# Small transposes of one row half grouped together, between the score products of an attention kernel

### What does this kernel compute?

```python
# attention: q, k, v are [4, 8, 1152, 64], float32
q_pool = q.reshape(B, H, S // 2, 2, D).mean(axis=3)
scores = scale * np.matmul(q_pool, k.transpose(0, 1, 3, 2))
attn = softmax(scores)                      # along the last axis
attn_out = np.matmul(attn, v)
# then two feed-forward layers on [2304, 512], d_ff = 2048
x = x @ w_in;  x = (x * np.cos(x)) @ w_out
h = x @ w_in2; y = np.where(h > 0, h, np.exp(np.minimum(h, 0)) - 1) @ w_out2
```

### What does the change do?

In the four slots of a pair that are not the mix slot, the transposes of probs and of the inputs that stood at four places between the scores now stand at two: the lower row half of both, then the upper row half of both. The products of the scores keep their number and shape; they now stand in three unbroken parts around the two groups, and two of them change places with a neighbour. The mix slot, the waits and the copies on the other engines are unchanged.

```diff
                     if turned:
                         turn_rest(n, 0)
+                    for e in prep:
+                        turn_input(e, 0)
                     if scored:
                         if i == 0:
...
                             score(p, i, 1, 1, 1)
+                            score(p, i, 1, 1, 2)
+                            score(p, i, 0, 1, 0)
                         else:
                             score(p, i, 1, 1, 2)
                             score(p, i, 0, 1, 1)
                             score(p, i, 1, 2, 0)
-                    for e in prep:
-                        turn_input(e, 0)
-                    if scored:
-                        if i == 0:
-                            score(p, i, 1, 1, 2)
-                            score(p, i, 0, 1, 0)
-                        else:
+                            score(p, i, 0, 1, 2)
                             score(p, i, 1, 2, 1)
-                            score(p, i, 0, 1, 2)
                     if turned:
                         turn_rest(n, 1)
+                    for e in prep:
+                        turn_input(e, 1)
                     if scored:
                         if i == 0:
                             pe.wait_ge(shared_bank_left, p * FULL + 1)
                             score(p, i, 1, 0, 0)
                             score(p, i, 0, 1, 1)
-                        else:
-                            score(p, i, 1, 2, 2)
-                            score(p, i, 0, 0, 0)
-                            pe.wait_ge(shared_bank_left, p * FULL + i + 1)
-                            score(p, i, 1, 0, 0)
-                    for e in prep:
-                        turn_input(e, 1)
-                    if scored:
-                        if i == 0:
                             score(p, i, 1, 0, 1)
                             score(p, i, 0, 1, 2).then_inc(scores_made[0], 1)
                             score(p, i, 1, 0, 2).then_inc(scores_made[1], 1)
                         else:
+                            score(p, i, 0, 0, 0)
+                            score(p, i, 1, 2, 2)
+                            pe.wait_ge(shared_bank_left, p * FULL + i + 1)
+                            score(p, i, 1, 0, 0)
                             score(p, i, 0, 0, 1)
                             score(p, i, 1, 0, 1)
```

### Where does the old version spend its time?

How to read it: one execution, slowest core, us unless ns; L and a number is a source line. 1 busy time by engine, 2 the same in 40 slices (tenths; PEclk the granted TensorE clock), 3 DMA queues, 4 the chain that set the end, 5 groups by cost and what they waited for, 6 DMA issues and landing times.

```text
span 1271.7 us, 26523 instructions
## 1 busy us (share of the span) xinstructions
PE 1243.2 (98%) x10104; PEld 1110.5 (87%) x10104; DVE 816.9 (64%) x1653; ACT 641.8 (50%) x1201; POOL 506.1 (40%) x576
## 2 busy tenths in 40 slices
PE   7999999999999989999999999998999999999998
PEld 6777777777778679999999999998999999999997
DVE  4788888888887779867776777773343434343433
ACT  3777777777777655434343443445432323232322
POOL 4677787787877356211111111126611111111110
PEclk7899999999999999999999999998999999999999
DMA  4333223322332023000000000013300000000000
GB/s 97 85 74 99 58 60 93 109 57 58 73 80 58 16 76 99 18 1 0 0 0 0 0 0 1 1 29 113 100 26 1 25 0 25 0 25 0 13 13 26
DMA packets 85920, 51.12 MB, mean 40 GB/s; under 512 B 40513, under 2 KB 75329, under 8 KB 85825
## 3 DMA queue, kind: packets, MB, share of 16 engines
q1 hardware_dynamic: 85824, 49.82, 14.9%
HBM read 45.09 MB, written 4.72 MB: 39 GB/s over the span
## 4 chain that ended last, share of the span: by engine, by line
PE 56%; DVE 4%; POOL 2%; ACT 2%; issue 1%; DMA 0%; ACTq 0%; SPq 0%; DVEq 0%; POOLq 0%
PE y_ps L1043 28%; PE h_ps L1020 28%; DVE act_out L1207 1%; POOL arg L997 1%; DVE act_out L1200 1%; POOL w_in_late_lo L982 1%; DVE act_out L1214 1%; POOL w_out_late_lo L982 0%; DVE act_out L1222 0%; DVE arg L1189 0%; ACT act_out L1110 0%; ACT g_hi L1127 0%; DVE x_lo L1182 0%; DMA stage<-in_moe_w_in_dram 0%; ACT x_hi L1164 0%
## 5 line engine op out<-in xcount | busy, mean ns | idle before, releaser
L1127 ACT ACTIVATE g_hi<-act_out 128x384 fp32r<-128x384 f32 x192 | 100.8, 525 | 252.7 <-DVE act_out L1222 214.3
L360 POOL TENSOR_SCALAR probs<-probs,exp_inv 128x1152 f32<-128x1152 f32 x144 | 175.2, 1228 | 101.7 <-DVE exp_inv L732 101.7
L1194 DVE TENSOR_SCALAR arg<-h_ps 128x384 f32<-128x384 f32 x96 | 53.5, 557 | 234.6 <-PE h_ps L1020 234.4
L672 ACT ACTIVATE probs<-probs,neg_max 128x1152 f32<-128x1152 f32 x144 | 181.2, 1259 | 30.2 <-DVE probs L742 30.1
L1020 PE MATMUL h_ps<-x_hi,w_in_late_lo 128*128 128x384 f32 x576 | 193.6, 336 | 0.0
L1020 PE MATMUL h_ps<-x_hi,w_in_late_hi 128*128 128x384 f32 x576 | 193.5, 336 | 0.0
L1020 PE MATMUL h_ps<-x_lo,w_in_late_hi 128*128 128x384 f32 x576 | 193.3, 336 | 0.0
L742 DVE TENSOR_SCALAR_CACHE_REDUCE probs<-score_ps 128x1152 f32<-128x1152 f32 x128 | 168.7, 1355 | 31.8 <-PE score_ps L417 31.8
L997 POOL TENSOR_SCALAR arg<-arg 128x384 f32<-128x384 f32 x96 | 63.0, 656 | 294.0 <-DVE arg L1189 294.0
L997 POOL TENSOR_SCALAR act_out<-act_out 128x384 f32<-128x384 f32 x96 | 51.0, 532 | 316.8 <-ACT act_out L1119 316.8
L435 PEld LDWEIGHTS ring_ps<-ident,probs 64*128 64x128 f32 x2592 | 124.1, 140 | 35.4 <-POOL probs L360 16.0
(11 more groups left out here) (101 smaller groups left out, 2912.2 us busy)
## 6 DMA issues: line engine op xcount, KB each, us to landing
k_raw<-in_k_dram SPq DMA_DIRECT2D x32, 288.0 KB, 4.3
v_raw<-in_v_dram SPq DMA_DIRECT2D x32, 288.0 KB, 3.1
q_raw<-in_q_dram SPq DMA_DIRECT2D x32, 256.0 KB, 3.7
stage<-in_moe_w_in_dram SPq DMA_DIRECT2D x32, 256.0 KB, 3.1
stage<-in_moe_w_out_dram SPq DMA_DIRECT2D x32, 256.0 KB, 2.7
out_dram<-stage SPq DMA_DIRECT2D x12, 192.0 KB, 2.1
out_dram<-stage SPq DMA_DIRECT2D x12, 128.0 KB, 2.3
q_raw<-in_q_dram SPq DMA_DIRECT2D x32, 32.0 KB, 3.6
```

The source lines that it names most:

```text
L360: nc.gpsimd.tensor_scalar(probs[:, r, hd, :], probs[:, r, hd, :], exp_inv[:, r, hd:hd + 1], 1.0, ALU.mult, ALU.mult).then_inc(probs_made, 1)
L672: nc.scalar.activation(probs[:, r, hd, :], probs[:, r, hd, :], ACT.Exp, bias=neg_max[:, r, hd:hd + 1], scale=-1.0, accum_out=exp_sum[:, r, ...
L1127: nc.scalar.activation(g_hi[:, j % HR, :], act_out[:, j % HR, :], ACT.Copy)\
```

### How fast was the old version?

| what | value |
|---|---|
| median of 3 runs | 1273.86 us (1271.64 to 1275.11) |
| profiled execution, own time | 1273.52 us |
| its span | 1271.7 us |
| TensorE matmul busy | 1243.2 us, 98% |
| TensorE weight loads busy | 1110.5 us, 87% |
| VectorE busy | 816.9 us, 64% |
| ScalarE busy | 641.8 us, 50% |
| GpSimd busy | 506.1 us, 40% |
| transposes of probs, L435 | 2592, mean 228 ns |
| score products, L417 | 1440, mean 366 to 395 ns |

### What did the forecast say?

The prediction took TensorE to set the pace and summed 0.15 (bank wait) + 0.1 (five in a row) - 0.15 (fewer interruptions) = +0.10 us per slot, over 60 slots 6 us: 1280 us, range 1268 to 1292 us.

### Faster or slower?

Slower: a run takes 1.2% more time than it did.

The change made the kernel slower. The changed kernel took 1289.59 us (median of 4 runs, 1286.94 to 1290.23), against 1274.48 us for the kernel before in the same comparison (1271.64 to 1275.34). The ratio is 1.012, with a 95% interval from 1.0103 to 1.0138; the difference of the medians is 15.1 us, or 1.2%.

The account below looks back on a forecast made before the run.

Parts of the forecast that it names:

- TensorE sets the pace in the attention, and the loss goes straight into the end: In the attention TensorE is busy 50.00 of 50 us; whatever the 2.3 us stretch gains or loses reaches the end.
- The forward input transposes will wait for their bank: In each slot, input transposes moved forward wait for VectorE to empty the first big transposes' bank: 0.15 us lost.
- Five transposes in a row cost 0.1 us: In each slot, five transposes in a row hold back the other half's product roughly 0.1 us more than three.
- fewer interruptions give back 0.15 us: In each slot, two of four turns to small transposes go, at about 0.1 us each; 0.15 us credited.
- The upper transposes come too late for the copies behind them: At the stretch's far end, upper transposes of probs come later, leaving little slack for the bank-freeing copy; no size given.
- The strongest way to the other side: Bank wait hides behind queued products, fewer interruptions save 0.12 us per slot: 1267 us; chance 0.25 for faster by over 0.3%.

### Why was the prediction right in direction and wrong in size?

**The main cause.** The change put the lower transposes of the next pair's inputs ahead of three score products (five in the first slot), but they write a PSUM bank that VectorE (ScalarE in the first slot) is still emptying. In three slots of four they could not start earlier than before: 1.07 us after the slot's first score product, against 1.08 us. In the first slot they started at 1.00 us instead of 1.29 us, and waited as well. TensorE's stream stood at this wait, and so did the products behind it, of both row halves: in the fourth slot the next product of the upper half started 0.52 us later than before (at 1.08 us and not at 0.56 us). Moving these lower transposes alone cost as much as the whole change, 1292.1 against 1273.2 us (ratio 1.0149, 1.0131 to 1.0166). With both groups kept whole and the lower one put back behind those products, the kernel took 1275.6 us (ratio 1.0016, 1.0006 to 1.0025). With the copy out of that bank cut to a quarter (the short copy in what follows), the time from the first to the last product of probs times v was 398.6 us in the changed order and 397.0 us in the order before; with the full copy it was 415.6 and 400.7 us.

**TensorE sets the pace in the attention, and the loss goes straight into the end: right for the loss, too simple for the pace.** The stretch from the first score product to probs times v grew from 2.95 to 3.25 us in the fourth slot, and probs times v, behind it, kept its 406 ns per product. But although TensorE was busy 50.00 of 50 us before, ScalarE's copy of the small transposes of probs (VectorE's in the first slot) stood on the path too: in the first, third and fourth slots of all seven kernels traced, the big transposes of head 1 started 0.14 to 0.15 us after the end of this copy.

**The forward input transposes will wait for their bank: right; the wait of 0.15 us: too small.** This is the step that failed. The prediction let the transposes want to start at 219.28 and the bank come free at about 219.43. It took the end of the copy at half of the 1.29 us of two copies, where the copy alone takes 0.69 us and ends at 219.42, and it left almost nothing for the way from there to the first transpose. This way took 0.15 us in each of the three kernels whose input transposes waited for the whole copy (in the changed kernel from 228.15 to 228.30). With both, the bank would have been free for them at 219.57, 0.29 us after 219.28; the input transposes stood 0.27 us longer than with the short copy. The cost of the wait was larger still, since the upper half stood longer than the transposes did: cutting the copy short took 3.25 - 2.91 = 0.34 us off the stretch of the changed order and 2.95 - 2.93 = 0.02 us off that of the order before. The wait that the change brought thus cost 0.32 us in the fourth slot, and not 0.15 us.

**Five transposes in a row cost 0.1 us, and fewer interruptions give back 0.15 us: neither was seen in the stretch.** With the short copy the stretch is 2.91 us in the changed order and 2.93 us in the order before. With the upper transposes alone grouped it is 221.66 - 218.71 = 2.95 us, as before, and the kernel took 1274.1 against 1273.2 us (ratio 1.0007, 0.9997 to 1.0016). The two terms together took 0.05 us off the prediction's sum, where 0.02 us are all that these slots show. But a stretch that ends on ScalarE's copy can hide a gain or a loss among the scores: with the short copy the last score product of the fourth slot started 2.19 us after the first in the changed order and 1.97 us in the order before. In the second slot, which has no big transposes of head 1, the stretch was 2.30 against 2.13 us (means of 13 pairs). Whether that is the group's own cost or what is left of the wait, these runs don't tell.

**The sum.** In place of 0.15 + 0.10 - 0.15 = 0.10 us it was 0.32 us for the wait and -0.02 us for the grouping, 0.30 us in the fourth slot. So of the 0.20 us that the sum lacked, 0.17 were the wait and 0.03 the credit for grouping. Times 60 slots the predicted 0.10 us made 6 us. The measured 15.1 us are 0.25 us per slot, since the slots are not alike. As means of 13 pairs, the stretch grew by 0.11, 0.36, 0.31 and 0.31 us from the first slot to the fourth (and the second slot's began 0.06 us sooner). The first lost the least: there ScalarE empties the bank of the input transposes, in 0.59 us where VectorE takes 0.69 us. The measured time lies near the end of the predicted range of 1268 to 1292 us; the width of the range took it in, and not the sum.

**The upper transposes come too late for the copies behind them: this happened.** The prediction named it and put nothing for it in the sum. There was no slack at all: the big transposes started 0.15 us after the copy's end before (220.65 and 220.80) and 0.14 us after (229.70 and 229.84). The copy started 0.30 us later because the wait for the other bank had put back the upper transposes that it takes. It is the path by which the wait reached the end of the stretch, and no cost of its own: with the short copy in the changed order the copy started 1.73 us after the slot's first product, against 1.77 us in the kernel before.

**The strongest way to the other side was a bank wait hidden behind queued products.** It was not hidden. At the wait nothing was queued ahead of it that lasted long enough: the lower half's last product had made room for the transposes of probs by 227.91, and the upper half's, started at about 227.55, was over by about 227.8 if it took the 0.23 us that such a product took before (218.83 to the next one at 219.06). The bank came free at 228.15 and the first transpose behind the wait started at 228.30. A later place in the stream does hide the wait: with both groups whole and the lower one three products later, the stretch was 2.95 us again.

**What stays open.** The kernel with both groups whole and the lower one late is still 2.4 us slower than the kernel before. In its first slot the stretch was 233.67 - 230.34 = 3.33 us, against 3.19 us before, which over 15 pairs would make 2.1 us; why that slot lost was not tried. The kernel with the lower transposes alone moved took 1292.1 us and the whole change 1289.6 us, each in its own comparison, and the intervals of the two ratios overlap; whether the rest of the change gave something back is not shown.

### What carries over to other kernels?

A change of order in an engine's stream moves work forward only if what it waits for is there; if not, it moves everything behind it back. So before pulling a transpose or a product forward, find in the trace when its output buffer is free, add the time from the end of the releasing instruction to the start of the waiting one as the same trace shows it (0.15 us here), and put independent products of both row halves ahead of it until then. Read a copy's length from a row that shows it alone, since two copies in one row overlap. And look for what the end of the stretch waits for: a busy TensorE was here held by ScalarE's copy as well. Grouping work of one kind brought nothing that could be measured here.

### What did the runs show of the hardware?

A score product of one row half starts ahead of transposes of the other half that stand before it in the stream. In the kernel before, the upper product of 512 columns follows the two transposes of probs in program order, yet starts at 219.06 and they at 219.18; in the changed kernel with the short copy it follows five transposes and starts at 227.52, ahead of the last three. Where a wait that was not yet met stood among the transposes, it did not start ahead of it: with the full copy it starts at 228.31, together with the first transpose behind the wait. The Trainium skill ("TensorE: Matmul & The Clock Gate", section "The mechanism") says that matmuls keep program order in their starts and ends. By the recorded starts of this case they don't across the two row halves, and the measurement decides. For the ends this case agrees, as far as the modelled ends allow: in the order before with the short copy, the two upper transposes of probs started at 226.95 and 227.02 and took 0.22 to 0.23 us, but ScalarE, which waited for them, started its copy at 227.58. The lower product ahead of them in the stream had started at 227.05 and took 0.47 us.

The time from the end of a copy to the first transpose that waited for its bank was 0.14 to 0.15 us, for VectorE's copy (228.15 to 228.30; with the lower transposes alone moved 227.54 to 227.69; with the lower group late 221.87 to 222.02) and for ScalarE's (220.65 to 220.80, 229.70 to 229.84, 227.96 to 228.11).
